# Attention, soft MoE and top-1 MoE: handing two weight segments on in quarters, and one matrix in halves

### What does this kernel compute?

```python
def _moe_ref(x, phi, w1, w2) -> np.ndarray:
    logits = x @ phi
    d = logits - logits.max(0, keepdims=True)
    d = np.exp(d)
    d /= d.sum(0, keepdims=True) + 1e-09
    slot_input = d.T @ x
    slot_input = slot_input.reshape(E, S_per_e, D)
    for e in range(E):
        h = np.maximum(slot_input[e] @ w1[e], 0.0)
        slot_out[e] = h @ w2[e]
    slot_out = slot_out.reshape(n_slots, D)
    c = logits - logits.max(1, keepdims=True)
    c = np.exp(c)
    c /= c.sum(1, keepdims=True) + 1e-09
    return (c @ slot_out).astype(np.float32)

def _moe2_ref(x, w_gate, w_output_gate, w1, w2) -> np.ndarray:
    logits = x @ w_gate
    e_idx = np.argmax(logits, axis=1)
    ...
    for e in range(E):
        mask = e_idx == e
        ...
        h = np.maximum(x[mask] @ w1[e], 0.0)
        ye = h @ w2[e]
        out[mask] = gate_w[mask, None] * eom[mask, e, None] * ye
    return out.astype(np.float32)

def reference(**kwargs):
    ...
    attn_out = _attn_ref(**attn_kwargs)
    B, H, S, D = attn_out.shape
    x = np.ascontiguousarray(attn_out.transpose(0, 2, 1, 3)).reshape(B * S, H * D)
    x = _moe_ref(x=x, **moe_kwargs)
    return _moe2_ref(x=x, **moe2_kwargs)
```

### Which lines change?

`up(0)`, the pair of experts 0 and 1, raises a new semaphore `first_up` after each of its first three chunks. The sync engine waits for it and then issues one quarter (0.5 MB) of `down(3)` and one of `down(4)` into the quarters of the two segments that this chunk has read; the fourth quarters wait for the end of `up(0)`. `down(7)` is issued as two transfers of half a matrix; the first counts on the matrix's own semaphore, the second on `last_half`, for which TensorE waits between the two halves of `down(7)`. `landing` follows the new counts; for `down(7)` it counts the first half alone.

```diff
--- before.py
+++ after.py
@@ -242,6 +242,8 @@
         z_added = sem("z_added")
         matrix_in = [sem(f"matrix_in{i}") for i in range(RING)]
         early_in = sem("early_in")
+        first_up = sem("first_up")
+        last_half = sem("last_half")
         dve_step = sem("dve_step")
         pe_glue = sem("pe_glue")
         combine_shifted = sem("combine_shifted")
@@ -359,7 +361,9 @@
 
         def landing(u):
 
-            return 16 * loads[u] + (48 if place[u] >= PRE else 0)
+            if u == ("down", E - 1):
+                return 16 * loads[u]
+            return 16 * loads[u] + (48 if place[u] >= PRE or place[u] < 2 else 0)
 
         def matrix(u):
             kind, e = u
@@ -456,8 +460,15 @@
                 seen[0] = max(seen[0], last + 1)
 
 
+            for i in range(4):
+                if i < 3:
+                    sp.wait_ge(first_up, i + 1)
+                else:
+                    sp.wait_ge(up_made, 1)
+                quarter(units[PRE + 4], i)
+                quarter(units[PRE + 5], i)
             for i, u in enumerate(units):
-                if i < PRE + 4:
+                if i < PRE + 6:
                     continue
                 if u[0] == "w2" and units[before_in[u]][0] == "hidden":
 
@@ -468,7 +479,11 @@
 
                     sp.wait_ge(gate_hot_used, 1)
                 src, dst = matrix(u)
-                sp.dma_start(dst, src).then_inc(matrix_in[place[u]], 16)
+                if u == ("down", E - 1):
+                    sp.dma_start(dst[:, 0:1], src[:, 0:1]).then_inc(matrix_in[place[u]], 16)
+                    sp.dma_start(dst[:, 1:2], src[:, 1:2]).then_inc(last_half, 16)
+                else:
+                    sp.dma_start(dst, src).then_inc(matrix_in[place[u]], 16)
             landed(len(units) - 1)
 
 
@@ -708,6 +723,8 @@
                         w = matrix(("up", 2 * pr + i // 2))[1]
                         ins = mm(bank[3 + pr % 2][32 * i:32 * i + NS, :], slot_in_t[:, c, :],
                                  w[:, c, (i % 2) * 512:(i % 2 + 1) * 512], start=(c == 0), stop=(c == KD - 1))
+                    if pr == 0 and c < KD - 1:
+                        ins.then_inc(first_up, 1)
                 ins.then_inc(up_made, 1)
 
             def turn_hidden(pr):
@@ -724,6 +741,8 @@
                 pe.wait_ge(hid_copied, e // 2 + 1)
                 w = matrix(("down", e))[1]
                 for half in range(2):
+                    if e == E - 1 and half == 1:
+                        pe.wait_ge(last_half, 16)
                     for m in range(4):
                         at = m * 128 + (2 * (e % 2) + half) * NS
                         ins = mm(bank[6][32 * m:32 * m + NS, :], hid_t[:, e // 2 % 2, at:at + NS],
```

### Where does the old version spend its time?

How to read it: one execution, slowest core, us unless ns; L and a number is a source line. 1 busy time by engine, 2 the same in 40 slices (tenths; PEclk the granted TensorE clock), 3 DMA queues, 4 the chain that set the end, 5 groups by cost and what they waited for, 6 DMA issues and landing times.

```text
span 516.3 us, 10939 instructions
## 1 busy us (share of the span) xinstructions
PE 463.2 (90%) x3740; PEld 268.5 (52%) x3741; DVE 218.3 (42%) x904; ACT 169.4 (33%) x391; POOL 190.9 (37%) x153
## 2 busy tenths in 40 slices
PE   3799899899897799668799999999999999999992
PEld 2687787787775523154444444444444444444441
DVE  1788988988897351038421122122122122121210
ACT  1477777777775210013211211111121112111110
POOL 2587877877877010002311132232231231331210
PEclk9999999999999989967799999999999999999997
DMA  9999999999999949999999680110110110100000
GB/s 150 161 247 209 252 270 206 253 270 225 231 289 321 309 179 399 429 427 412 421 400 377 244 310 25 39 43 22 43 43 22 43 42 23 43 22 3 3 0 0
DMA packets 98356, 95.63 MB, mean 185 GB/s; under 512 B 86856, under 2 KB 87352, under 8 KB 95128
## 3 DMA queue, kind: packets, MB, share of 16 engines
q1 hardware_dynamic: 93704, 73.38, 51.0%
q10 hardware_dynamic: 1008, 14.68, 7.3%
q0 software_dynamic: 3616, 7.20, 4.2%
HBM read 88.56 MB, written 8.52 MB: 188 GB/s over the span
## 4 chain that ended last, share of the span: by engine, by line
PE 61%; POOL 17%; issue 7%; DMA 7%; DVE 4%; ACT 2%; SPq 1%; POOLq 0%; ACTq 0%; DVEq 0%
PE bank L849 43%; POOL arena L521 9%; POOL arena L516 8%; DMA arena<-in_moe_w_dram 6%; PE bank L833 4%; PE bank L786 2%; PE bank L655 2%; PE bank L587 2%; PE bank L602 1%; PE bank L709 1%; DVE arena L1053 1%; PE bank L665 1%; DMA arena<-in_q_dram 1%; PE bank L632 1%; PE bank L824 1%
## 5 line engine op out<-in xcount | busy, mean ns | idle before, releaser
L849 PE MATMUL bank<-arena 128*128 x496 | 225.1, 601 | 0.0
L849 PEld LDWEIGHTS bank<-arena 128*128 128x128 f32 x496 | 90.0, 191 | 103.0 <-issue 99.5
L555 POOL DMA_INDIRECT out_dram<-arena,tok_sorted x31 | 31.4, 1014 | 191.8 <-ACT arena L1244 191.8
L1092 DVE TENSOR_SCALAR arena<-bank 128x256 f32<-128x256 f32 x124 | 44.0, 417 | 91.2 <-PE bank L833 91.2
L516 POOL TENSOR_TENSOR arena<-arena,row_inv 96x1024 f32<-96x1024 f32 x32 | 60.6, 1894 | 30.6 <-DVE row_inv L919 30.6
L521 POOL TENSOR_TENSOR arena<-arena,row_max 96x1024 f32<-96x1024 f32 x32 | 60.6, 1893 | 12.4 <-DVE row_max L926 12.4
L926 DVE CUSTOM_DVE_ANT_0 arena<-bank,masks 96x128 f32<-96x128 f32 x256 | 55.0, 277 | 9.4 <-PE bank L587 9.4
L1244 ACT ACTIVATE arena<-bank,gate_sorted 128x512 f32<-128x512 f32 x31 | 21.3, 687 | 103.6 <-PE bank L849 103.6
L1100 DVE COPY arena<-arena 128x128 f32<-128x128 f32 x31 | 7.0, 226 | 98.7 <-DMA arena<-rows_scratch,tok_sorted 98.7
L587 PE MATMUL bank<-arena 64*96 64x128 f32 x512 | 39.4, 298 | 4.7 <-ACT arena L1145 4.7
L1237 ACT COPY arena<-bank 128x128 f32<-128x128 f32 x31 | 8.3, 267 | 103.4 <-PE bank L824 103.4
(11 more groups left out here) (170 smaller groups left out, 459.0 us busy)
## 6 DMA issues: line engine op xcount, KB each, us to landing
arena<-in_moe_w_dram SPq DMA_DIRECT2D x21, 2048.0 KB, 10.0
arena<-in_moe_w_dram ACTq DMA_DIRECT2D x7, 2048.0 KB, 9.4
arena<-in_moe_w_dram SPq DMA_DIRECT2D x16, 512.0 KB, 6.7
arena<-in_v_dram SPq DMA_DIRECT2D x32, 240.0 KB
arena<-in_q_dram SPq DMA_DIRECT2D x32, 192.0 KB, 4.8
arena<-in_k_dram SPq DMA_DIRECT2D x20, 192.0 KB, 4.3
arena<-in_k_dram SPq DMA_DIRECT2D x4, 240.0 KB
arena<-in_k_dram SPq DMA_DIRECT2D x4, 176.0 KB
```

Of the source, the lines that this page charges most:

```text
L555: pool.indirect_dma_start(out=out, out_offset=bass.IndirectOffsetOnAxis(ap=tok_sorted[:, j:j + 1].bitcast(U32), axis=0), in_=o_sb[:, j % 2 ...
L849: ins = mm(bank[4 + par][:, :], h_t[:, par, f * 128:(f + 1) * 128], w2_all[:, bass.ds(e * SEG + f * DM, DM)], start=(f == 0), stop=(f == K ...
L1092: ins = vec.tensor_scalar(h_t[:, j % 2, 2 * r * 128:(2 * r + 2) * 128], bank[r][:, 0:256], 0.0, None, ALU.max)
```

### What were the times without the change?

| | before |
|---|---|
| median of 3 runs | 521.17 us (518.5 to 521.72) |
| the profiled execution's own time | 518.34 us |
| its span | 516.3 us |
| mean granted TensorE clock | 0.964 |
| PE busy | 463.2 us (90%) |
| DVE, ACT, POOL busy | 218.3, 169.4, 190.9 us |
| q1, the queue of the weights | 93704 packets, 73.38 MB |
| HBM read and written | 88.56 MB, 8.52 MB |
| chain that ended last, by engine | PE 61%, POOL 17%, issue 7%, DMA 7%, DVE 4% |

### Faster or slower?

Run time went down by 0.5%.

The change takes 518.79 us (median of 20 runs, 514.04 to 521.68) against 520.61 us of the kernel before (20 runs, 518.5 to 523.48): 0.995 times the time, 95% interval 0.9929 to 0.9971. A second set of 12 runs of the same kernel gave 518.6 us against 519.99 us, 0.9979 (0.9955 to 1.0003). By these ratios it is 1.1 to 2.6 us faster, by the medians 1.4 to 1.8; 3.7 were forecast. The ratios are taken over the runs in the fast state alone and are not the quotients of the medians, so the two can differ by some tenths of a per cent.

A forecast was written before the change was run, and what follows sets the result against it. Weight transfers were taken to set the end between the last attention tile and the routing. Early start 3.7, dry queue -1.0 and halves +1.0 gave 3.7 us off 521.17: 517.5 us, 8 in 10 between 514.0 and 520.5.

The forecast's parts named there:

- The stream starts 3.7 us earlier: Ahead of the weight stream: down(3) and down(4) begin during up(0), not after it, and the stream's end moves 3.7 us earlier.
- From then on the supply doesn't hold them up; the queue runs dry for about 1 us: Behind the first quarters: up(0)'s chunks free space fast enough; waiting for down(3) before issuing down(5) costs about 1 us.
- 1 MB per chunk, which the engines need 2.5 us for: Transfers of down(3) and down(4): each chunk of up(0) releases 1 MB, which the DMA engines move in 2.5 us.
- The halves give 1.0 us: End of the stream: eight of down(7)'s sixteen matmuls (1.97 us together) run before the last data, 1.0 us less.
- All of it reaches the end: After down(7): the glue waits for it and the expert loop follows serially, so all 3.7 us should reach the end.
- The other side: the clock: Glue and hidden: granted clock falls differently, costing 4 to 5 us; 522 us with the dry queue; slower by over 1%: 0.04.

### Why was the prediction right, and what made its number too good?

**The outcome and its cause.** The change is 1.1 to 2.6 us faster (0.995 and 0.9979 of the time before in two sets of runs), where 3.7 us were forecast: 2.7 from the quarters of down(3) and down(4), 1.0 from the halves of down(7). What it gains comes from down(7) in halves: split alone, the kernel took 519.58 us against 520.26 us, 0.9967 (0.9934 to 1.0; the interval touches 1, the traces below bear the gain out). The quarters alone came out at 0.999 and 1.0005, no gain. Their early start is real, but it is given back in the transfers. The sum of the parts (1.7 us by the ratio, and nothing) is the change's own gain within its interval. So the forecast, a small gain well inside its range, was right in part by luck: the larger of its two gains failed, and the smaller one was enough for the sign.

**"The stream starts 3.7 us earlier": right.** From the start of up(0) to the first transfer of down(3) it was 5.67 us before and 2.0 us in the change, in both its traces and in all kernels with this edit. TensorE's slow first matmuls (half the clock) had been read rightly as the time to be had. Other traces with down(3) whole have 5.1 to 5.4 us, so 3.1 to 3.7 us are won.

**"From then on the supply doesn't hold them up; the queue runs dry for about 1 us": the mis-sized term.** From the first issue of down(3) to the last data of down(7) it was 30.6 us before and 35.0 and 32.5 us in the two traces of the change. That is 1.9 to 4.4 us lost instead of 1.0. Counted from the packets, 6.3 MB, the size of three matrices, had been moved 18.8 us after the first issue before, and after 21.9 and 21.6 us in the change. Two things are in these 3 us:

- The dry queue. down(5) may go out only when down(3) has landed. Interleaved, down(3) and down(4) end together, and a landing counts when the slowest of the DMA engines is through. The rate sank over some microseconds to 172, 147 and 106 GB/s while some DMA engines still worked on the quarters and nothing stood behind them. With down(5) freed of this wait the 6.3 MB took 20.6 us, 1.0 to 1.3 less, and the kernel 517.31 us, 0.9922 (0.9892 to 0.9952); with down(6) freed too it was 0.992. In the kernel before, whose whole matrices keep the queue full, the same freedom (of down(5) and down(6)) gave nothing: 0.9986 (0.9961 to 1.0011). This part was sized about rightly.
- The quarters, which the forecast let come at the full rate, "1 MB per chunk, which the engines need 2.5 us for". They don't. With all eight issued together behind up(0), where no waiting for chunks is in it, the last data came 34.4 us after the first issue, 3.7 us later than with whole matrices. And with the wait for the landing lifted the 6.3 MB still took 20.6 and 20.8 us, about 2 us more than before. With the store moved as well it was 18.0 against 16.7. So 1.3 to 2.0 us are lost here, and the forecast put this at nothing. Its cause is open (below).

A third thing stands beside them and is no difference between the two kernels. Amid these transfers GpSimd stores 384 KB, in rows of 128 bytes (96 packets of 4 KB in the profile). With this store held back until down(4) was used, the change took 516.71 us, 0.9925 (0.9894 to 0.9956), and the 6.3 MB 19.8 us. In the kernel before the same move took the 6.3 MB from 18.8 to 16.7 us, the same 2 us, though the time stayed at 0.9999 (0.9967 to 1.0031): in its trace down(7) ran at the low clock and took 1.3 us longer. With all of it, down(5) and down(6) freed and the store moved, the 6.3 MB took 18.0 us and the time was 513.3 us, 0.9871 (0.9839 to 0.9903). The gains of the two remedies, about 0.4% each, about add up to that; that they need each other isn't shown.

The Trainium skill, in DMA: Bandwidth & Descriptors, section "Why a DMA increments its semaphore by 16 and not by 1", says that a transfer runs on up to sixteen engines which finish independently, and that all have to be through before the data may be used. The traces agree: with all quarters behind up(0) the share of busy DMA engines fell over four microseconds, 0.67, 0.46, 0.22 and 0.08, before down(5) had any data moving. The same page, section "Issuing engines are not separate DMA queues", says that what GpSimd issues runs interleaved on the same sixteen engines. The trace of the change agrees: its packets and those of the weights were moved side by side from 190.8 to 194.1 us, and the rate of 401 and 430 GB/s before fell to 373 and 336.

**"The halves give 1.0 us": right, a little low.** After the last data, eight matmuls of down(7) took 1.11 us in seven of eight traces with halves, and 1.98 us in one, where the clock had fallen to half. With the matrix whole, sixteen took 1.97, 1.97, 2.48, 3.31 and 3.47 us in five traces; in the last three the clock fell ahead of them or among them. The means are 1.2 and 2.6 us, 1.4 us apart. TensorE waits 3.0 to 3.6 us for the whole matrix and 1.4 us or less for the second half. But the wait alone doesn't decide: after 3.04 us the clock was high in one trace (1.97 us) and low in another (3.47 us).

**"All of it reaches the end": right as far as it can be seen.** From the end of down(7) to the first main matmul of the expert loop it was 38.8 us before and 38.1 to 39.5 us in the other traces, the change's two at 38.1 and 39.0. From there to the end it was 257.9 us before, 258.1 to 259.4 us in the others. Which wait ends last ahead of the loop hangs on the clock. Before, the chain went over the matmuls of hidden at half clock:

```profile
244.81 6.31 PE bank L786 x64
```

In the first trace of the change those ran at the high clock, and the gather of the first combine rows ended last instead:

```profile
245.33 7.67 DMA arena<-rows_scratch,tok_sorted
```

So a faster clock there isn't passed on in full, and no part of the early start is seen to be lost there.

**The other side: the clock.** It was given as the way to lose 4 to 5 us. In the first trace of the change it did fall at 216 us, in that of before only after 222 us, and it took away the gain of the halves there, 0.9 us; no more than that. With the quarters alone it cost more in one trace: the last data came 34.3 us after the start of up(0), 2.0 us earlier than before, but the sixteen matmuls behind it took 1.5 us longer.

**What stays open.** The quarters go slowly by themselves, and no run tells why. With down(3) alone in quarters the kernel took 518.81 us, like the change, and down(3) landed 11.1 us after its first quarter against 8.5 us whole; the store's packets came only behind the slow stretch. Even with the store moved and down(5) and down(6) freed there are two microseconds at 233 and 238 GB/s with the engines busy throughout. Quarters of the same size are loaded under the attention's last tiles too, and there the rate is as uneven: 413 GB/s from 165 to 170 us in the change, 217, 184, 213 and 246 GB/s from 173 to 177 us in the kernel before, with the engines busy for 0.74 to 0.97 of the time.

### What carries over to other kernels?

A transfer that starts earlier is worth only what the queue behind it keeps: cutting two matrices into interleaved pieces makes them land together, and a rule such as "issue the next when the one two before has landed" then finds nothing in flight. Before the start is moved, look at what the landing releases, and measure whether the pieces come as fast as the whole did; here they took 1.3 to 2.0 us longer even without that rule. A store of another engine that shares the DMA engines is worth moving for its own sake (about 2 us of transfer, with pieces and without). With both remedies the change took 513.3 us against 520.9; the kernel before with both wasn't run, so how much of that is the early start isn't shown. Halving the last transfer that the serial work waits for was the cheap part and the one that gained: 1.4 us in the traces, 0.9967 (0.9934 to 1.0) in the time.

### What did the runs show that was not expected?

The start-up decides up to 4 us of the time before the change acts, though all kernels have the same attention. The same two GpSimd subtractions in the first trace of the change and in its second:

```profile
22.55 1.89 POOL L536 TENSOR_TENSOR arena<-arena,row_max 96x1024 f32<-96x1024 f32 x1
...
31.02 1.89 POOL L536 TENSOR_TENSOR arena<-arena,row_max 96x1024 f32<-96x1024 f32 x1
```

```profile
24.02 1.89 POOL L536 TENSOR_TENSOR arena<-arena,row_max 96x1024 f32<-96x1024 f32 x1
...
34.82 1.89 POOL L536 TENSOR_TENSOR arena<-arena,row_max 96x1024 f32<-96x1024 f32 x1
```

The lead is 1.5 us at the first, 3.8 us at the second, and it stays: up(0) begins at 178.9 us in one and at 183.2 us in the other. Two executions differ there by more than the change is worth. Measuring from the start of up(0) takes this out, but not all of the spread: from there to the last data of down(7) the change took 37.0 us in one trace and 34.5 in the other, so one profile of each kernel (36.3 us before, 37.0 us after) pointed the wrong way.

A store of 384 KB that nobody waits for until 235 us was worth about 2 us of transfer at the place where it stood, more than its share of the engines' time: 96 packets of 0.19 us on sixteen engines are an estimated 1.1 us. Beside it the weights' packets of 4 KB took up to 0.20 us instead of 0.16. With down(5) and down(6) freed, down(5) landed 23.2 us after the first issue with the store there and 19.1 us with the store moved, one trace each.
